# Moving the splits of the first layer's weights within the early steps of an attention and two-layer MoE kernel

**Profile.** The page is one execution under the profiler, slowest core; times in us unless marked ns, Lnnn a source line. Parts: engine busy times, 40 slices in busy tenths (PEclk is TensorE's granted clock), DMA queues, the critical chain, the costliest instruction groups (busy, mean ns, idle before and its releaser), DMA issues.

```text
span 924.1 us, 14320 instructions
## 1 busy us (share of the span) xinstructions
PE 884.6 (96%) x5440; PEld 741.9 (80%) x5440; DVE 407.1 (44%) x1104; ACT 352.1 (38%) x772; POOL 104.5 (11%) x83
## 2 busy tenths in 40 slices
PE   6778879999999999999999999999999999999997
PEld 2445557777777778778899999999999999999996
DVE  5667787676766665355524321121122112112112
ACT  4556576556665553344534221121121112112111
POOL 1000000000000000115436110010010001001000
PEclk9889899999999999999999999999999999999999
DMA  5132111111111000400324000000000000000000
GB/s 182 42 122 81 52 41 40 40 38 32 42 41 41 15 15 14 138 1 1 103 54 118 1 35 1 1 34 0 0 1 33 0 0 34 0 0 34 0 0 34
DMA packets 36803, 33.73 MB, mean 36 GB/s; under 512 B 5776, under 2 KB 27280, under 8 KB 36752
## 3 DMA queue, kind: packets, MB, share of 16 engines
q1 hardware_dynamic: 36752, 33.06, 11.8%
HBM read 28.33 MB, written 4.72 MB: 36 GB/s over the span
## 4 chain that ended last, share of the span: by engine, by line
PE 89%; DVE 6%; ACT 2%; issue 2%; DMA 1%; SPq 0%; POOL 0%; DVEq 0%; ACTq 0%
PE m_bk L1059 8%; PE s_bk L1082 6%; PE tt_bk L1182 5%; PE s_bk L1184 5%; PE s_bk L1182 5%; PE s_bk L1183 5%; PE tt_bk L1184 5%; PE tt_bk L1183 5%; PE tt_bk L996 5%; PE o_bk L1082 5%; PE m_bk L1199 4%; PE m_bk L1198 4%; PE m_bk L1197 4%; PE s_bk L948 3%; PE o_bk L1004 3%; PE s_bk L1059 2%
## 5 line engine op out<-in xcount | busy, mean ns | idle before, releaser
L885 DVE TENSOR_TENSOR gv<-gv,s_bk 128x384 f32<-128x384 f32 x71 | 39.4, 554 | 281.5 <-PE s_bk L1184 281.5
L478 ACT ACTIVATE p_nat<-p_nat,negmax 128x512 f32<-128x512 f32 (+2 forms) x144 | 83.0, 578 | 79.7 <-DVE negmax L705 79.7
L547 ACT ACTIVATE gv<-tt_bk 128x384 f32<-128x384 f32 x70 | 34.4, 492 | 198.7 <-PE tt_bk L1184 198.7
L554 ACT CAST gv_hi<-gv 128x384 fp32r<-128x384 f32 x72 | 36.9, 513 | 156.6 <-PE m_bk L1199 135.9
L1182 PE MATMUL s_bk<-x_hi,w_hi 128*128 128x384 f32 x288 | 96.4, 335 | 0.0
L1183 PE MATMUL s_bk<-x_lo,w_hi 128*128 128x384 f32 x288 | 96.3, 334 | 0.0
L1184 PE MATMUL s_bk<-x_hi,w_lo 128*128 128x384 f32 x288 | 96.3, 334 | 0.0
L1182 PE MATMUL tt_bk<-x_hi,w_hi 128*128 128x384 f32 x280 | 94.9, 339 | 0.1
L1184 PE MATMUL tt_bk<-x_hi,w_lo 128*128 128x384 f32 x280 | 94.5, 338 | 0.0
L1183 PE MATMUL tt_bk<-x_lo,w_hi 128*128 128x384 f32 x280 | 94.1, 336 | 0.0
L888 DVE TENSOR_TENSOR gv_lo<-gv,gv_hi 128x384 fp32r<-128x384 f32 x72 | 51.9, 720 | 46.4 <-ACT gv_hi L554 46.4
(11 more groups left out here) (142 smaller groups left out, 1763.0 us busy)
## 6 DMA issues: line engine op xcount, KB each, us to landing
qkT<-in_q SPq DMA_DIRECT2D x16, 288.0 KB, 2.8
qkT<-in_k SPq DMA_DIRECT2D x16, 288.0 KB, 3.2
out<-o_sb SPq DMA_DIRECT2D x18, 256.0 KB, 2.0
v_raw<-in_v SPq DMA_DIRECT2D x16, 256.0 KB, 2.7
w_raw<-in_moe_w_gate SPq DMA_DIRECT2D x12, 256.0 KB, 4.7
w_raw<-in_moe_w_val SPq DMA_DIRECT2D x12, 256.0 KB, 5.0
w_raw<-in_moe_w_out SPq DMA_DIRECT2D x12, 256.0 KB, 5.6
xT<-in_moe_w_in SPq DMA_DIRECT2D x1, 2048.0 KB, 9.1
```

Of the source, the lines that this page charges most:

```text
L478: nc.scalar.activation(p_tile(g, tile), p_tile(g, tile), ACT.Exp, bias=negmax[:, n:n + 1], scale=-1.0, accum_out=den[:, n:n + 1]).then_inc ...
```

**Starting point.**

| what | value |
|---|---|
| time, median of 3 executions | 925.82 us (925.45 to 927.73) |
| profiled execution: its time, its span | 925.89 us, 924.1 us |
| TensorE (PE) matmuls busy | 884.6 us, 96% |
| VectorE (DVE) busy | 407.1 us, 44% |
| ScalarE (ACT) busy | 352.1 us, 38% |
| GpSimd (POOL) busy | 104.5 us, 11% |
| chain that ended last | PE 89%, DVE 6%, ACT 2%, issue 2%, DMA 1% |

**Computes.**

```python
def _attn_ref(q, k, v, M_prev, z_prev, beta):          # B, H, S, D = 4, 8, 576, 64
    scores = scale * np.matmul(q, k.transpose(0, 1, 3, 2))
    scores = np.where(causal, -1000000000.0, scores)
    scores = scores - scores.max(-1, keepdims=True)
    a = np.exp(scores)
    a /= a.sum(-1, keepdims=True) + 1e-09
    local = np.matmul(a, v)
    q_p = phi(q)
    mem_out = einsum(q_p, M_prev) / (einsum(q_p, z_prev) + 1e-06)
    return g * mem_out + (1 - g) * local

def _moe_ref(x, w_in, w_out, g_ln):                    # 2304 x 512, 512 x 1024, 1024 x 512
    h = x @ w_in
    e = np.exp(h - h_max)
    sm = e / (np.sum(e, axis=-1, keepdims=True) + 1e-09)
    solu = h * sm
    ln = (solu - mu) / np.sqrt(var + 1e-06) * g_ln
    return ln @ w_out

def _moe2_ref(x, w_gate, w_val, w_out):                # inner width 1536
    gate = 1.0 / (1.0 + np.exp(-(x @ w_gate)))
    return (gate * (x @ w_val)) @ w_out
```

**Change tried.** Where each block of w_hi and w_lo is computed is now given by separate tables, with places in the middle of a step beside the one at its end. On ScalarE (the first two parts of the diff) a place in the middle lies between the exponentials 5 and the first copy of turned probabilities, and the end place stays where it was. On VectorE the end place is gone: the splits are put behind the scaling of the memory output, or behind the feature map phi. Input weights: ScalarE does block 0 in the middle and blocks 1 and 2 at the end of step 1 and block 3 at the end of step 2 (before: 0 and 1, then 2 and 3); VectorE does block 0 in step 1, blocks 1 and 2 in step 2, block 3 in step 3. Output weights: ScalarE does blocks 0 to 5 in step 4 and 6 and 7 in step 5 (before: block 0 in step 4, 1 and 2 in step 5, 3 to 7 in step 6); VectorE does 0 and 1 in step 4, 2 to 5 in step 5, 6 and 7 in the middle of step 6. The number and form of the instructions is unchanged.

```diff
--- before.py
+++ after.py
@@ -306,8 +306,11 @@
             return xT[:, f // 2:f // 2 + 1, a:a + DM]
 
 
-        W1_AT = {1: (0, 1), 2: (2, 3)}
-        W2_AT = {4: (0,), 5: (1, 2), 6: (3, 4, 5, 6, 7)}
+
+        W1_HI_MID, W1_HI_END = {1: (0,)}, {1: (1, 2), 2: (3,)}
+        W1_LO_MEM, W1_LO_PHI = {2: (1,), 3: (3,)}, {1: (0,), 2: (2,)}
+        W2_HI_MID, W2_HI_END = {4: (0, 1)}, {4: (2, 3, 4, 5), 5: (6, 7)}
+        W2_LO_MEM, W2_LO_PHI = {5: (2, 3), 6: (6, 7)}, {4: (0, 1), 5: (4, 5)}
 
         def x_done(t):
 
@@ -564,6 +567,10 @@
                     keep_both(g - 2)
                 for n in range(2, 6):
                     exp_tile(g, n)
+                for c in W1_HI_MID.get(g, ()):
+                    split_w1(c)
+                for f in W2_HI_MID.get(g, ()):
+                    split_w2(f)
                 if g:
                     keep_pt(g - 1, 0)
                     keep_pt(g - 1, 2)
@@ -576,9 +583,9 @@
                 feature_relu(g + 1)
                 exp_tile(g, 8)
                 feature_exp(g + 1)
-                for c in W1_AT.get(g, ()):
+                for c in W1_HI_END.get(g, ()):
                     split_w1(c)
-                for f in W2_AT.get(g, ()):
+                for f in W2_HI_END.get(g, ()):
                     split_w2(f)
 
             def step(g, t):
@@ -821,18 +828,22 @@
                 if g:
                     scale_memory(g - 1, 0)
                     scale_memory(g - 1, 1)
+                    for c in W1_LO_MEM.get(g, ()):
+                        split_w1(c)
+                    for f in W2_LO_MEM.get(g, ()):
+                        split_w2(f)
                     keep_pt(g - 1, 1)
                 unit_max(g, 4)
                 unit_max(g, 5)
                 if g:
                     keep_pt(g - 1, 3)
                 feature(g)
+                for c in W1_LO_PHI.get(g, ()):
+                    split_w1(c)
+                for f in W2_LO_PHI.get(g, ()):
+                    split_w2(f)
                 unit_max(g, 6)
                 normalize(g, 0)
-                for c in W1_AT.get(g, ()):
-                    split_w1(c)
-                for f in W2_AT.get(g, ()):
-                    split_w2(f)
 
             def step(g, t):
                 if g < PAIRS:
```

**After the run.** The edit saved 1.6% of the run time.

| kernel | median us | range us | ratio to before, 95% interval |
|---|---|---|---|
| before | 925.95 | 925.45 to 927.73 | |
| changed | 911.40 | 909.17 to 912.65 | 0.9837, 0.9813 to 0.9861 |

What follows compares the result with a forecast made beforehand. No engine is full in early steps; the ScalarE-to-VectorE hand-off at step ends holds up the next maximum and TensorE, which is full from the seventh step. Gains 6 + 1.5 + 1.5 = 9 us give 917 us, range 912 to 922.

Steps and rivals of the forecast that it cites:

- forecast sum of 9 us: Whole kernel: 6 us from steps 1 and 2, 1.5 from steps 4 and 5, 1.5 from step 6.
- the adverse case: ScalarE's end blocks and VectorE's middle pairs become new waits, TensorE's clock falls in shortened gaps: 928 us; slower 0.02.
- The gain of steps 1 and 2: Ends of steps 1 and 2: hand-off from ScalarE to VectorE leaves the path, about 3 of 3.24 us each, 6 together.
- The charge for the pair of splits in the middle of step 6: Middle of step 6: two splits come back on VectorE, where ScalarE and TensorE wait for it, costing 1.49 us.
- The splits leaving the end of step 6: End of step 6: VectorE's splits of 2.25 us and one more of 0.744 us on the chain go.
- Steps 4 and 5: Ends lose one and two splits of 0.744 us; ScalarE's four and two conversions there delay exponentials; 1.5 us gained for both.
- the low parts fit into VectorE's idle places: VectorE's 1.91 and 2.23 us idle places hold one 1.222 us split or a 1.49 us second-weight pair at no cost.

**Why the prediction was wrong.**

The forecast was faster, 917 us, with a range of 912 to 922 us; measured were 911.40 us. The direction and the mechanism were right: VectorE, which executes in order, stood at the end of its early steps behind splits that waited for ScalarE, and the next maximum and TensorE waited behind it. The main cause of the measured gain of 14.55 us is that hand-off: with TensorE's clock held at the full level in both kernels by added matmuls, the change shortened the early steps by 11.6 us together. About 3 us came through TensorE's clock. The forecast sum of 9 us was too small by 5.5 us, in these terms:

- **The clock had no term in the sum; it stood only in the adverse case.** This term, put at nothing, is the step that failed, together with the size of the next one. The clock gave about 2.9 us. The kernel before ran at the half level for 23.9 us of its early steps; the profile before showed it in slices and I did not price it. With matmuls of the identity in TensorE's gaps and no split moved the kernel before took 920.5 us in place of 926.3, so the half level cost it 5.8 us; the same done to the changed kernel took it from 911.4 to 908.6 us, so there it costs 2.8. With one-column matmuls at the same places the half level returned and the time was 925.9 us. The adverse case, that the clock would fall in the shortened gaps, came true only in part: in the profiled execution of the changed kernel two of three half-level stretches lie where the kernel before had the full level, but the total fell from 23.9 to 10.2 us. The Trainium skill describes in "TensorE: Matmul & The Clock Gate", section "HAM oscillation — how this bites in real kernels", a kernel in which waits of TensorE for transfers put the clock back to half again and again. These traces agree that waits do it, but shorter ones than in that example were enough: from 24 to 103 us no wait of TensorE in the kernel before was longer than 1.81 us.
- **The gain of steps 1 and 2 was mis-sized: "about 3 us of the 3.24 in each", 6 us together.** Measured at full clock: 3.87 and 3.85 us, 7.7 together. The forecast took the whole hand-off as 3.24 us, counted from where the chain of waits enters ScalarE's copy. But VectorE's last normalization had ended 4.62 us before its next maximum: it was idle for 2.35 us, because the copy stood behind three other ScalarE operations, and then split for 2.36 us. The bound to take was VectorE's own gap, 4.62 us. In the changed kernel it is 0.20 us, so VectorE restarts 4.4 us earlier, of which 3.87 us arrive.
- **The charge for the pair of splits in the middle of step 6, 1.49 us, was zero.** From tail maximum to tail maximum the step that holds it took 19.92 us with it and with it moved to the next step. The splits leaving the end of step 6 were in turn counted too high: 1.71 us came from that end, against 3.0 forecast. Net 1.5 forecast, 1.7 measured; that this term fits is luck, two errors that cancelled.
- **Steps 4 and 5: 1.5 us forecast, 2.2 measured** (1.77 + 0.64 at the ends, -0.24 for what was put into step 4). ScalarE's four and two copies at the ends, for which the forecast took off a part of the gain, delay nothing that shows: with ScalarE left as before and VectorE's splits of steps 1, 2, 4 and 5 moved alone the kernel took 912.3 us, with ScalarE's moved alone 921.8 us.
- **That the low parts fit into VectorE's idle places was right.** Block 0 behind the feature map phi in step 1, and the blocks of steps 2 and 3, cost nothing: these steps take 15.01 and 14.70 us at full clock, as long as those of the kernel before that held no split. The rows behind it were poor evidence, though: the 1.91 and 2.23 us of idle time came from a stretch at the half level (38.1 to 51.7 us); at the full level VectorE idled 1.14 and 1.08 us at these places of step 1, less than the 1.22 us of one split.

The terms corrected: 7.7 + 2.2 + 1.7 + 2.9 = 14.5 us. The 2.9 us are what the other three leave of 14.55; the medians of the runs with added matmuls put the clock at 3.0.

**What to carry to other kernels.**

When an engine that runs in order waits near the end of a step for another engine's side job, price the move by the whole gap on the waiting engine, from its last useful operation to its next one, and place the job where the engine idles for something else. Where TensorE has such gaps and the profile shows a granted clock under 1, give the clock a term of its own, and measure it: matmuls of 128 columns whose result nobody reads, put into the gaps, showed it here in one run (5.8 us of 926), and in the changed kernel they gave 2.8 us more and executions within 0.16 us of each other. Idle times read at the half level were longer here than at the full one (1.91 against 1.14 us), so read places for a job where the clock is full. Before work is moved to an idle GpSimd, look at what VectorE does at that time.

**What the runs showed of the hardware.**

- Busy time on the page does not tell whether the clock stays up. The kernel before was run with matmuls added in TensorE's gaps, once of one column and once of 128. From 24 to 41 us, at a granted clock of 1.00 in both, TensorE was busy 14.00 and 14.03 us of 17; then the clock fell to half with one column (925.9 us in all) and stayed with 128 (920.5 us).
- The clock differs between executions of one program: a variant with two splits moved to step 7 took 908.92 us at a clock of 1.000 and 913.9 us at 0.992.
- GpSimd holds up some of VectorE's operations for as long as its own lasts. While GpSimd subtracted (2.4 us for 128x1024), VectorE's scaling of 128x128 took 1.34 us in the mean of four (0.28 us otherwise) and an operation on three columns 2.32 us (0.16 us otherwise), ending when GpSimd's did; with all low parts on GpSimd the kernel took 932.8 us, slower than before the change (925.9 us beside it), though a later start of the first layer and more time at the half level had a part in that. Two of VectorE's row maxima of 128x512, which read PSUM, kept their 0.68 us while GpSimd scaled weights in the same run (73.5 to 74.8 us). The Trainium skill describes this in "SBUF — State Buffer", section "SBUF: two separate sides", as an exclusive lock on ports that the two engines share, held for a whole instruction; the trace agrees for these operations.
